# Products on constant tiles in TensorE's waits of a greedy assignment

## The edit

A constant tile `busy` and a PSUM tile `psi` that nobody reads are added. TensorE multiplies `huge` (a constant) with `busy`: once with 384 columns after the cross products, once with 512 after the fold product, in every round, and three times with 512 columns after `psa` in the rounds that have no `gate_product` (the first three of each phase).

```diff
+        psi = ctx.enter_context(nc.psum_tensor("greedy_psi", [P, 512], F32))
+        busy = sb("busy", [P, 512], BF16)
...
+            def keep_busy(times, n):
+
+                for _ in range(times):
+                    nc.tensor.matmul(psi[:, 0:n], huge[:, :], busy[:, 0:n], start=True, stop=True)
+
...
             def phase(i):
                 for r in range(ROUNDS):
                     cross(i, r, J)
+                    keep_busy(1, 384)
 
                     pe.wait_ge(folded, i * ROUNDS + (r + 1))
                     nc.tensor.matmul(psg[:, :, :], fold16[:, :], masked[:, :, :], start=True, stop=True).then_inc(counted, 1)
+                    keep_busy(1, 512)
 
                     pe.wait_ge(judged, i * ROUNDS + (r + 1))
                     nc.tensor.matmul(psa[:, :], huge[:, :], hit[:, :], start=True, stop=True).then_inc(united, 1)
                     if r >= GATE_FROM:
                         weights.gate_product(pe, i, r - GATE_FROM, gate_w, psq)
+                    else:
+                        keep_busy(3, 512)
...
+            step(V.memset(busy[:, :], 1.0))
```

## The computation

```python
def _moe_ref(x, w_gate, w1, w2):
    N, D = x.shape
    E = w_gate.shape[1]
    cap = N // E
    flat = (x @ w_gate).flatten()
    order = np.argsort(-flat)
    assigned = -np.ones(N, dtype=np.int64)
    counts = np.zeros(E, dtype=np.int64)
    for idx in order:
        tok, e = (int(idx) // E, int(idx) % E)
        if assigned[tok] >= 0 or counts[e] >= cap:
            continue
        assigned[tok] = e
        counts[e] += 1
        if (assigned >= 0).all():
            break
    ...
    for e in range(E):
        mask = assigned == e
        h = np.maximum(x[mask] @ w1[e], 0.0)
        out[mask] = h @ w2[e]
```

## The kernel as it stood

| | |
|---|---|
| time, median of 3 runs | 1894.72 us (1889.57 to 1898.25) |
| the profiled execution's own time | 1886.75 us |
| its span in the trace | 1884.9 us |
| TensorE busy (PE) | 1422.4 us, 75% |
| TensorE weight loads (PEld), overlapping PE | 1157.0 us, 61% |
| VectorE busy (DVE) | 1086.9 us, 58% |
| ScalarE busy (ACT) | 645.6 us, 34% |
| mean granted TensorE clock | 0.828 |

### One profiled run, no edit

How to read it: one execution, slowest core, us unless ns; L and a number is a source line. 1 busy time by engine, 2 the same in 40 slices (tenths; PEclk the granted TensorE clock), 3 DMA queues, 4 the chain that set the end, 5 groups by cost and what they waited for, 6 DMA issues and landing times. The chain is left out here.

```text
span 1884.9 us, 35766 instructions
## 1 busy us (share of the span) xinstructions
PE 1422.4 (75%) x11222; PEld 1157.0 (61%) x11223; DVE 1086.9 (58%) x2864; ACT 645.6 (34%) x961; POOL 328.9 (17%) x404
## 2 busy tenths in 40 slices
PE   1659969633244433487999999999299999999997
PEld 0213337432133322386888888888189999999996
DVE  0124413266577777784666777777556656656653
ACT  0101112154411111003555555555244444444442
POOL 1000000000000000002444444442212222222222
PEclk8779989655555555558999999999699999999999
DMA  9755557488622222001111222223411111111110
GB/s 188 221 208 184 194 163 254 147 281 286 221 90 90 67 70 87 3 31 53 38 50 48 74 86 85 88 87 98 131 44 47 52 44 51 45 45 49 47 41 4
DMA packets 91727, 192.97 MB, mean 102 GB/s; under 512 B 10469, under 2 KB 59642, under 8 KB 89844
## 3 DMA queue, kind: packets, MB, share of 16 engines
q1 hardware_dynamic: 76356, 146.98, 24.4%
q0 software_dynamic: 15296, 45.00, 7.7%
HBM read 138.02 MB, written 56.28 MB: 103 GB/s over the span
## 5 line engine op out<-in xcount | busy, mean ns | idle before, releaser
L1350 PE MATMUL two_psh<-two_xT,up_high 128*128 128x256 f16 x1472 | 360.7, 275 | 0.9 <-DVE two_xT L1519 0.9
L1367 PE MATMUL two_psy<-down_high,two_hT 128*128 x1472 | 360.0, 273 | 0.8 <-DVE two_hT L1510 0.8
L1367 PE MATMUL one_psy<-down_high,one_hT 128*128 (+1 forms) x1280 | 317.0, 276 | 0.6 <-DVE one_hT L1510 0.6
L1350 PE MATMUL one_psh<-one_xT,up_high 128*128 128x256 f16 x1280 | 315.5, 275 | 0.8 <-DVE one_xT L1519 0.8
L1350 PE MATMUL two_psh<-two_xT,up_low 128*128 128x256 f16 x736 | 202.1, 275 | 0.0
L1367 PE MATMUL two_psy<-down_low,two_hT 128*128 x736 | 200.6, 273 | 0.0
L1367 PE MATMUL one_psy<-down_low,one_hT 128*128 (+1 forms) x640 | 176.6, 276 | 0.0
L625 PE MATMUL greedy_psx<-greedy_reached,greedy_best_open 128*88 128x77 bf16 (+1 forms) x672 | 67.6, 272 | 143.7 <-DVE greedy_reached L704 143.7
L1350 PE MATMUL one_psh<-one_xT,up_low 128*128 128x256 f16 x640 | 175.9, 275 | 0.0
L1510 DVE TENSOR_TENSOR two_hT<-two_hid,two_hT 128x1024 f16<-128x1024 f32 x92 | 112.4, 1222 | 84.7 <-ACT two_hT L1414 84.7
L1350 PEld LDWEIGHTS two_psh<-two_xT,up_high 128*128 x1472 | 145.0, 99 | 18.2 <-issue 1.1
(11 more groups left out here) (276 smaller groups left out, 2609.8 us busy)
## 6 DMA issues: line engine op xcount, KB each, us to landing
stage<-in_moe_w SPq DMA_DIRECT2D x64, 1024.0 KB, 5.3
two_xg<-x_scratch SPq DMA_DIRECT2D x46, 265.0 KB, 2.7
zr<-z_scratch SPq DMA_DIRECT2D x20, 512.0 KB, 3.7
u_scratch<-ut SPq DMA_DIRECT2D x20, 512.0 KB, 2.8
z_scratch<-zt SPq DMA_DIRECT2D x21, 480.0 KB
uc<-u_scratch SPq DMA_DIRECT2D x21, 480.0 KB
xt<-in_x SPq DMA_DIRECT2D x21, 468.0 KB
y_scratch<-yt SPq DMA_DIRECT2D x21, 468.0 KB
```

The costliest lines, as they stand in the source:

```text
L1350: last = nc.tensor.matmul(psh[:, j, :], weights.up[a][:, bass.ds(e, 1), k * F + j * P:k * F + (j + 1) * P].rearrange("p o f -> p (o f)"), ...
L1367: last = nc.tensor.matmul(psy[:, q, 0:W], hT[s][:, a, j, q * P:(q + 1) * P], weights.down[b][:, bass.ds(e, 1), j, 0:W], start=(j == 0 and ...
```

## A guess before measuring

The greedy stage was taken as a serial chain between VectorE and TensorE, with TensorE at 1.2 GHz. Rounds 12.6 us, plus tails about 2, less delays about 1, were given as 13 us: 1882 us, between 1872 and 1898.

## Measured

Run time stayed within half a per cent, down by 0.34%.

The changed kernel takes 1887.24 us (median of 10 runs, 1881.72 to 1890.34) where the kernel before takes 1894.01 us (10 runs, 1889.04 to 1899.43). The ratio is 0.9966, with a 95% interval from 0.9952 to 0.9980: about 6.4 us less, between 4 and 9. The profiled execution's span is 1879.8 us (before: 1884.9), and its mean granted clock is 0.847 (before: 0.828).

What follows compares the result with a forecast made beforehand.

Steps and rivals of the forecast that it cites:

- the number of rounds at full clock: Greedy searches: five phases with about 9 rounds each at full clock, 45 x 0.28 = 12.6 us.
- Does the clock rise?: TensorE in the greedy stage: the change can only pay if its clock rises from 1.2 to 2.4 GHz; held in doubt.
- The likeliest case: Greedy searches: the clock rises and about 9 rounds in each of five phases run at full clock; 13 us less, 1882 us.
- The prediction's second case: Greedy searches: the clock rises but drops soon, with thin fills after a phase's third round; 3 to 5 us remain, 1890 us.
- What is a round at full clock worth?: Greedy round of 3.39 us: cross products save 0.21 us, fold and third product perhaps 0.07, so 0.28 us.
- VectorE's weight split: Rounds from the third phase on: VectorE's work before the masking limits the cross products' gain to at most 0.25, say 0.21 us.
- Do the added products delay the chain?: Fills at 1.2 GHz: at most 0.1 us of delay in each of the few rounds before the clock rises, about 1 us.
- The strongest way to a slower kernel: Clock never rises and fills queued ahead of the chain's products delay each of 55 rounds by 0.15 us: 1903 us.
- The first two phases give nothing: First two phases of the greedy stage: no gain, since their result waits for the scan of the weights.
- The tails: A term added to the gain of the five phases' rounds at full clock: about 2 us.

## Afterwards

### Why the prediction was right or wrong

The prediction named 1882 us as the likeliest time, in a range from 1872 to 1898. The measured time is 1887.24 us beside 1894.01 us for the kernel before, a ratio of 0.9966 (0.9952 to 0.9980). So the direction was right and the gain about half of the 13 us forecast (its terms, 12.6 + 2 - 1, make 13.6). It lies within 0.5%, which had been given a chance of 0.43, against 0.46 for more. The step that failed is the number of rounds at full clock: the sum took about 9 of a search's 11 rounds, and the trace shows 2 to 4.

The main cause of the outcome: the added products lift TensorE's clock from 1.2 to 2.4 GHz in the second or third of a search's 11 rounds, and it falls again in the fifth, after the last of the long ones. A round at full clock takes 3.08 instead of 3.40 us. In the five phases that count, 14 of 55 rounds were shortened, and their searches went from 192.19 to 188.00 us, which is 4.2 of the 6.4 us measured by the ratio. The rest lies within the interval of the ratio (about 4 to 9 us). Another 1.6 us lie between the two traces behind the searches, where in the kernel before the clock fell back once, for about 3 us, at the start of an expert pass and in the changed kernel it didn't; that the change did this isn't shown.

- **Does the clock rise?** The prediction expected it, with doubt. It did: in one search the granted clock went 0.50, 0.79, 1.00 in the first three rounds. It needed both kinds of product. With only the short ones (384 and 512 columns in every round), or only the long ones (three of 512 in the first three rounds), it stayed at 0.50 and the rounds took 3.40 us, as before. The Trainium skill, page "TensorE: Matmul & The Clock Gate", section "Part 1: The HAM clock gate", says that "the default state is throttled, and activity releases the throttle". The trace agrees in that added work released it; but in the kernel before, TensorE counted as busy for all of 8 us at a granted clock of 0.50, so there the measurement decides: being counted as busy did not release it.
- **Does it stay up?** The likeliest case took it for granted for the rest of a search; this is the step that failed. The prediction's second case, a clock that drops soon, with 3 to 5 us won and 1890 us, is what the trace shows: 4.2 us won in the searches. The fall isn't due to the narrow gate products, which begin in the same rounds: with them moved behind the search the clock fell in the fifth round all the same, in six searches of seven. It isn't a fixed time either: with the long products put into all rounds, six of seven searches kept 2.4 GHz through the fifth and sixth rounds, and one of them to its end, gate products included; that one took 35.51 instead of 38.4 us. Five such searches would save about 14.7 us (an estimate, 5 x 2.93), which is the size that the prediction's sum had. But with the same products the clock fell in the seventh round of five searches, and in the fifth round of another. So the missing long products are what lets it fall in the fifth round, in six searches of seven; what it takes to hold the clock through a whole search is open.
- **What is a round at full clock worth?** Forecast 0.28 us, measured 0.32 (3.40 to 3.08). The cross products went from 0.81 to 0.54 us, the fold product from 0.25 to 0.21, the third from 0.19 to 0.18. The prediction held that VectorE's weight split would cap the gain on the cross products at 0.25 us, say 0.21; 0.28 us was won (the masking started 0.57 instead of 0.85 us after the first cross product), just up to where the split ended. The split cost nothing: rounds of the first two phases, which have none, take the same 3.08 us.
- **Why not half?** Twice the clock doesn't halve a small product: the fold product, of 77 columns, took 0.25 us at the low and 0.21 us at the high clock. By the Trainium skill, page "TensorE: Matmul & The Clock Gate", section "Single matmul latency", a lone product of 77 columns takes (219 + 77)/1.2 = 247 ns at the low and (398 + 77)/2.4 = 198 ns at the high clock, as an estimate. The trace agrees at the low clock and lies 6% above it at the high one.
- **Do the added products delay the chain?** Forecast up to 0.1 us in the rounds before the rise, measured nothing: those rounds take 3.39 to 3.40 us, as before (the very first 3.46, as before). The strongest way to a slower kernel, 0.15 us in each of 55 rounds, needed products that don't fit their waits at half clock. The change's fit. Three long ones behind a gate product don't: with them put into all rounds, a round in which the clock was down took 4.10 instead of 3.40 us.
- **The first two phases give nothing.** Right. Their searches became 1.3 us shorter in sum, but TensorE still waited for the scan of the weights, for 15.31 us (before: 14.93); the third phase began no earlier (first comparison at 511.61 us, before 510.94).
- **The tails.** Forecast 2 us from the products at a search's end; measured nothing, since the clock was down by then. In the later phases the stretch from a search's last comparison to the next search's first took 16.33 us before and after. Where the clock was up behind a search, with the long products in all rounds, it took 16.09 us, so even then the term would be about 1.2 us (an estimate, 5 x 0.24).

### What to carry to other kernels

Filling TensorE's waits with unread products can shorten a chain of small dependent products, but price the rise and the hold of the clock separately: read the granted clock round by round, not as a mean. A fill costs nothing as long as it ends, at half clock, before the next product of the chain can start; a fill that fits only at full clock turns into a delay when the clock falls. And count only rounds in which nothing else, here a scan of weights, ends last.

### What was not expected of the hardware

- With the long products in all rounds, five of the seven searches lost the clock in the seventh round, during or right after a wait longer than the others (1.16 to 1.17 us of idle TensorE in the traces of phases 2 to 7), while the fifth phase's, with the same instructions and the same 1.17 us, kept it. The first phase's search lost it in the fifth round and kept it from the seventh on. Why the same program holds in one phase and not in another isn't shown.
- After such a fall, 3.91 us of busy TensorE in each window of 4.10 us went with a clock of 0.50 for several rounds, and in two of those five searches it did not come back before the last round. In the kernel before, TensorE was counted busy for all of 8 us at 0.50. A busy share alone didn't tell the clock.
- Two kinds of fill that did nothing apart from each other (rounds of 3.40 us) shortened 2 to 4 rounds of each phase together.
